# Expert up products with the high and low rows side by side: one product of 512 columns for two of 256

## The edit

The high and low rows are kept side by side in one tile, `xT`, so that one product with the high weights takes both, 512 columns. The sum of the high rows' products is in a bank's left half, that of the low rows in its right half; the product of the low weights with the high rows goes to the left half. A group of two chunks now fills two banks, so four banks hold two groups, and group g uses the banks of group g-2. ScalarE copies the right halves to SBUF (`rest`), VectorE adds the left halves to them (`add_up`), and the relu and its split read that sum from SBUF.

```diff
-        xT_hi = small("xT_hi", [P, KD, W], F32R)
-        xT_lo = small("xT_lo", [P, KD, W], F32R)
+        xT = small("xT", [P, KD, 2, W], F32R)
+        xT_hi, xT_lo = xT[:, :, 0, :], xT[:, :, 1, :]
...
+        h_rest = at("h_rest", [P, KF, W], d_next[0] - KF * W * 4)
+        h_sum = at("h_sum", [P, KF, W], d_next[0])
...
-        hT_bank = [b.rearrange("p (f t) -> p f t", f=2) for b in (bank12[:, 0, :], bank12[:, 1, :], bank3[:, :], bank4[:, :])]
+        hT_bank = [bank12, bank34]
...
-                    if f % 2 == 0 and later(t):
-                        eng.wait_ge(relu_lo_ok[g], t)
+                    if f % 2 == 0 and g >= 2:
+                        eng.wait_ge(sum_ok[g - 2], t + 1)
+                    if f % 2 == 0 and g < 2 and later(t):
+                        eng.wait_ge(sum_ok[g + 2], t)
+                    both = hT_bank[g % 2][:, f % 2, :]
                     for c in range(KD):
-                        eng.matmul(hT_bank[g][:, f % 2, :], w1_hi[:, c, chunk], xT_hi[:, c, :], start=(c == 0), stop=False)
-                        eng.matmul(hT_bank[g][:, f % 2, :], w1_hi[:, c, chunk], xT_lo[:, c, :], start=False, stop=False)
-                        last = eng.matmul(hT_bank[g][:, f % 2, :], w1_lo[:, c, chunk], xT_hi[:, c, :], start=False, stop=(c == KD - 1))
+                        if c == KD - 1:
+                            eng.matmul(both[:, 0:W], w1_lo[:, c, chunk], xT_hi[:, c, :], start=False, stop=False)
+                        last = eng.matmul(both, w1_hi[:, c, chunk], xT[:, c, :, :].rearrange("p a t -> p (a t)"),
+                                          start=(c == 0), stop=(c == KD - 1))
+                        if c < KD - 1:
+                            eng.matmul(both[:, 0:W], w1_lo[:, c, chunk], xT_hi[:, c, :], start=False, stop=False)
...
-                for g in range(KF // 2):
+                def rest(g):
                     eng.wait_ge(upT_done[g], t + 1)
                     if g == 0 and later(t):
                         eng.wait_ge(y_done[1], t)
-                    eng.activation(reluT_hi[:, 2 * g:2 * g + 2, :], hT_bank[g], ACT.Relu).then_inc(relu_hi_ok[g], 1)
+                    eng.activation(h_rest[:, 2 * g:2 * g + 2, :], hT_bank[g % 2][:, :, W:2 * W], ACT.Copy).then_inc(rest_ok[g], 1)
+
+                def relu(g):
+                    eng.wait_ge(sum_ok[g], t + 1)
+                    eng.activation(reluT_hi[:, 2 * g:2 * g + 2, :], h_sum[:, 2 * g:2 * g + 2, :], ACT.Relu).then_inc(relu_hi_ok[g], 1)
+
+                rest(0)
+                for g in range(KF // 2 - 1):
+                    rest(g + 1)
+                    relu(g)
+                relu(KF // 2 - 1)
...
-                for g in range(KF // 2):
+                def add_up(g):
+                    eng.wait_ge(rest_ok[g], t + 1)
+                    eng.tensor_tensor(h_sum[:, 2 * g:2 * g + 2, :], hT_bank[g % 2][:, :, 0:W], h_rest[:, 2 * g:2 * g + 2, :], ALU.add).then_inc(sum_ok[g], 1)
+
+                def split(g):
                     eng.wait_ge(relu_hi_ok[g], t + 1)
-                    eng.scalar_tensor_tensor(out=reluT_lo[:, 2 * g:2 * g + 2, :], in0=hT_bank[g], scalar=0.0,
+                    eng.scalar_tensor_tensor(out=reluT_lo[:, 2 * g:2 * g + 2, :], in0=h_sum[:, 2 * g:2 * g + 2, :], scalar=0.0,
                                              in1=reluT_hi[:, 2 * g:2 * g + 2, :].bitcast(F32),
                                              op0=ALU.max, op1=ALU.subtract).then_inc(relu_lo_ok[g], 1)
+
+                add_up(0)
+                for g in range(KF // 2 - 1):
+                    add_up(g + 1)
+                    split(g)
+                split(KF // 2 - 1)
```

More of the change, by code:

```diff
@@ L314, in attention_moe_solu_kernel @@
         bank12 = ctx.enter_context(nc.psum_tensor("bank12", [P, 2, HALF], F32))
-        bank3 = ctx.enter_context(nc.psum_tensor("bank3", [P, HALF], F32))
-        bank4 = ctx.enter_context(nc.psum_tensor("bank4", [P, HALF], F32))
+        bank34 = ctx.enter_context(nc.psum_tensor("bank34", [P, 2, HALF], F32))
+        bank3, bank4 = bank34[:, 0, :], bank34[:, 1, :]
         bank567 = ctx.enter_context(nc.psum_tensor("bank567", [P, 3, HALF], F32))
@@ L401, in attention_moe_solu_kernel @@
         upT_done = [sem(f"upT_done{g}") for g in range(KF // 2)]
+        rest_ok = [sem(f"rest_ok{g}") for g in range(KF // 2)]
+        sum_ok = [sem(f"sum_ok{g}") for g in range(KF // 2)]
         relu_hi_ok = [sem(f"relu_hi_ok{g}") for g in range(KF // 2)]
```

## The program it belongs to

```python
def _moe_ref(x, modality_id, w_gate, modality_bias, w1, w2):
    N, D = x.shape                      # 4608, 512
    logits = x @ w_gate + modality_bias[modality_id]
    e_idx = np.argmax(logits, axis=1)
    ...
    for e in range(E):                  # 8 experts, w1[e] 512 x 1024, w2[e] 1024 x 512
        mask = e_idx == e
        if not mask.any():
            continue
        h = np.maximum(x[mask] @ w1[e], 0.0)
        out[mask] = gate_w[mask, None] * (h @ w2[e])
    return out.astype(np.float32)
```

## Baseline

| what | value |
|---|---|
| time, median of 3 runs (1125.45 to 2710.25) | 1129.21 us |
| the profiled execution: own time, span | 1130.63 us, 1128.9 us |
| TensorE busy, share of the chain that ended last | 94%, 91% |
| VectorE, ScalarE busy over the span | 48%, 34% |
| mean granted TensorE clock | 0.968 |
| up products L917, L918, L919 | x608 each, 32 to a tile: 19 tiles |
| relu high part, L1189 ScalarE 128x512 | x76, mean 597 ns |
| relu low part, L1492 VectorE 128x512 | x76, mean 691 ns |
| split of down weights, L1509 VectorE 128x2048 | x6 (2 for an expert: three experts are used), median 2290 ns |
| TensorE's waits, 222 to 262 us | 9.8 us for rows' DMA, 1.6 us for L1485 |

### Its profile

How to read it: one execution, slowest core, us unless ns; L and a number is a source line. 1 busy time by engine, 2 the same in 40 slices (tenths; PEclk the granted TensorE clock), 3 DMA queues, 4 the chain that set the end, 5 groups by cost and what they waited for, 6 DMA issues and landing times.

```text
span 1128.9 us, 20391 instructions
## 1 busy us (share of the span) xinstructions
PE 1057.8 (94%) x7378; PEld 921.7 (82%) x7378; DVE 545.3 (48%) x1385; ACT 381.2 (34%) x608; POOL 329.3 (29%) x342
## 2 busy tenths in 40 slices
PE   2699999279999999999999999999999999999998
PEld 1588788169999999999999988888888888888886
DVE  2466467851114111121231216776776677677665
ACT  2455465221124112221332213333433333343333
POOL 1799940336246540011100101211212121121210
PEclk9699899579999999999999999999999999999999
DMA  9999912375114311121111111111111111111110
GB/s 235 208 233 269 300 69 86 158 287 189 47 37 149 94 47 46 37 40 56 46 46 37 47 38 38 46 37 46 37 46 46 37 39 45 46 37 46 44 40 29
DMA packets 42360, 97.77 MB, mean 87 GB/s; under 512 B 11600, under 2 KB 11600, under 8 KB 41808
## 3 DMA queue, kind: packets, MB, share of 16 engines
q1 hardware_dynamic: 19648, 48.76, 15.1%
q0 software_dynamic: 9728, 28.39, 8.2%
q10 hardware_dynamic: 12944, 20.06, 4.8%
HBM read 64.62 MB, written 32.58 MB: 86 GB/s over the span
## 4 chain that ended last, share of the span: by engine, by line
PE 91%; DVE 3%; DMA 2%; POOL 1%; issue 1%; SPq 1%; ACT 1%; ACTq 0%; POOLq 0%; DVEq 0%
PE bank L917 7%; PE bank L918 7%; PE bank L919 7%; PE bank L934 6%; PE bank L933 6%; PE bank L1003 6%; PE bank L938 6%; PE bank L1008 6%; PE bank L984 6%; PE bank L1004 6%; PE bank L980 6%; PE bank L979 6%; PE bank L814 4%; PE bank L788 3%; PE bank L799 3%; PE bank L994 3%
## 5 line engine op out<-in xcount | busy, mean ns | idle before, releaser
L1492 DVE SCALAR_TENSOR_TENSOR reluT_lo<-bank,reluT_hi 128x512 fp32r<-128x512 f32 x76 | 51.9, 691 | 312.6 <-ACT reluT_hi L1189 310.8
L917 PE MATMUL bank<-xT_hi,w_hi 128*128 128x256 f32 x608 | 173.0, 285 | 1.6 <-DVE xT_lo L1485 1.6
L918 PE MATMUL bank<-xT_lo,w_hi 128*128 128x256 f32 x608 | 172.9, 284 | 0.0
L919 PE MATMUL bank<-xT_hi,w_lo 128*128 128x256 f32 x608 | 172.9, 284 | 0.0
L933 PE MATMUL bank<-w_hi,reluT_hi 128*128 128x512 f32 x304 | 120.2, 395 | 0.0
L917 PEld LDWEIGHTS bank<-xT_hi,w_hi 128*128 128x128 f32 x608 | 117.6, 193 | 2.7 <-issue 2.0
L934 PE MATMUL bank<-w_lo,reluT_hi 128*128 128x512 f32 x304 | 118.5, 390 | 0.0
L918 PEld LDWEIGHTS bank<-xT_lo,w_hi 128*128 128x128 f32 x608 | 117.6, 193 | 0.7
L919 PEld LDWEIGHTS bank<-xT_hi,w_lo 128*128 128x128 f32 x608 | 117.6, 193 | 0.0
L1003 PE MATMUL bank<-wout_hi,hidT_hi 128*128 128x512 f32 x288 | 115.1, 400 | 0.7 <-ACT hidT_hi L1271 0.7
L1004 PE MATMUL bank<-wout_lo,hidT_hi 128*128 128x512 f32 x288 | 112.3, 390 | 0.0
(11 more groups left out here) (202 smaller groups left out, 2008.4 us busy)
## 6 DMA issues: line engine op xcount, KB each, us to landing
raw<-in_moe_w_dram SPq DMA_DIRECT2D x6, 2048.0 KB, 9.6
y_slot<-y_res ACTq DMA_DIRECT2D x38, 256.0 KB, 2.1
k_raw<-in_k_dram SPq DMA_DIRECT2D x12, 768.0 KB, 20.3
q_raw<-in_q_dram SPq DMA_DIRECT2D x64, 144.0 KB, 13.1
v_raw<-in_v_dram SPq DMA_DIRECT2D x8, 1152.0 KB
x_tok<-x_pair ACTq DMA_DIRECT2D x4, 2304.0 KB, 9.6
y_slot<-zero_row SPq DMA_DIRECT2D x1, 3584.0 KB, 33.0
win_raw<-in_moe_w_in_dram SPq DMA_DIRECT2D x1, 2048.0 KB, 15.0
```

The source lines that it names most:

```text
L917: eng.matmul(hT_bank[g][:, f % 2, :], w1_hi[:, c, chunk], xT_hi[:, c, :], start=(c == 0), stop=False)
L918: eng.matmul(hT_bank[g][:, f % 2, :], w1_hi[:, c, chunk], xT_lo[:, c, :], start=False, stop=False)
L919: last = eng.matmul(hT_bank[g][:, f % 2, :], w1_lo[:, c, chunk], xT_hi[:, c, :], start=False, stop=(c == KD - 1))
```

## On the chip

New time over old: 1.017, so slower.

The kernel with the change takes 1145.9 us (median of 4 runs, 1145.3 to 1149.7) where the kernel before took 1128.3 us: ratio 1.017, 95% interval 1.014 to 1.021. It is 17.6 us slower. One of the four executions of the kernel before took 2710.25 us; it is in this median and not in the ratio, and without it the median is 1127.5 us. The profiled execution spans 1143.9 us, 15.0 us more than that of before.

A forecast was written before the change was run, and what follows sets the result against it. TensorE, 91% of the chain of waits, was taken as the bound: 1129.2 - 10.3 + 6.6 + 7.0 = 1132.5, with a little better packing 1131.5 us, no change. Range 1122 to 1139 us, with 0.95 on within 2%.

The forecast's parts named there:

- merged products: TensorE's up step: a pair of 256-column products (0.240 us) becomes one of 0.223; 0.54 us a tile, 10.3 us over 19 tiles.
- the three pauses: TensorE waits before up group 2 for sums behind the down-weight split: about 7 us in first tile, 3.3 us twice later.
- half clock after the pauses: TensorE's clock falling after it pauses: mentioned only as a possibility for the range, with no size in the sum.
- the high end of the range: Whole kernel at 1139 us: a fallen TensorE clock after the pauses.
- The low end of the range: Whole kernel at 1122 us: smaller pauses and 0.33 us per pair of 256-column products.
- Plain tiles: Tiles that begin no expert: copy (0.60 us) and sum (0.69 us) fit under group 1 (2.75 us), about 1.3 us spare.
- the strongest way to slower: Copy and sum take over 2.75 us in every tile, costing 1.3 us a tile: 1155 us; slower had chance 0.04.

## Afterwards

### Why the prediction was wrong

The prediction was 1131.5 us, within 1122 to 1139; it was 1145.9 us. The main cause of the loss was foreseen: TensorE pauses three times in the up step, because a group shares its banks with the group two before it, and the sum that frees them stands in VectorE's queue behind the split of a new expert's down weights. Three terms of the sum were wrong, all to the same side: the half clock behind the pauses was left out, the gain of the merged products was taken more than twice too large, and the pauses were 2.2 us too short.

| term | forecast | measured |
|---|---|---|
| the three pauses | +13.6 | +15.8 |
| half clock after the pauses | 0 in the sum | +5.4 |
| merged products | -10.3 | -4.3 |
| sum | +3.3 | +16.9 |

The medians moved by 17.6 us. Of the 0.7 us that are left, 0.5 lie at the edges of the pauses: start to start, less one product each, TensorE loses 16.3 us in them.

1. **The pauses: right in cause and count, 2.2 us short.** The forecast had 7 us in the first tile and 3.3 us in each of the two others; the profile had 8.2, 3.8 and 3.8. Sharing the banks alone, in the kernel before and with its products as they were, gave the same pauses (15.6 us) and 1147.2 us. Taking the first two sums ahead of the split, with all else as changed, took them away and gave 1124.5 us. In the last pause TensorE went on 1.6 us after the split of the weights ended, where 0.8 was forecast: VectorE idles 0.8 us between the split and the next sum, which was counted as nothing. Group 1 was over 0.3 us later than forecast, which leaves 0.5 us more for the pause.

2. **The clock: the term that was left out.** A fallen clock was named as the high end of the range and given no size in the sum. In all three pauses the granted clock fell from 1.00 to 0.50, and the products behind them ran at 0.50 for 5.0, 2.8 and 5.0 us. A chunk of 128 hidden features (eight products) takes 2.56 us there and 1.41 at 1.00, so these 12.8 us do the work of 7.1 and cost 5.7. The stage's start gives 0.4 of that back (an estimate), since there the clock rose 0.8 us earlier after the first up product. That it is a cost apart from the wait was shown by filling the first pause with 34 products that nobody reads: the clock stayed at 1.00, and the first tile took 27.3 us in place of 30.2; 2.3 of these 2.9 us are the clock, and 0.5 is a sum that was ready earlier.

3. **The merged product: right in direction, less than half in size.** The forecast took 0.240 us for two products of 256 columns and 0.223 us for one of 512. The first figure is right. The second came from the distance of two reads that each wait for 24 products, and that distance, 5.35 us, isn't the pace: the starts lie 227 ns apart in the down step, 5.44 us for 24. Why the reads lie closer is open. And in the up step, next to products of 256 columns, those of 512 take 233 to 241 ns, of which the 256 ones give only some back (113 to 118 ns in place of 120 for half of them). One of 512 and one of 256 take 353 ns where three of 256 took 360: a gain of 7 ns and not of 17. The low end of the range had 0.33 us for that pair, which no row gave. A group went from 2.88 to 2.83 us, 0.23 us a tile in place of 0.54. Undone alone in a kernel without pauses, the merged product was worth 3.6 us by the whole times and 4.1 in the stretch from the first y_res to the last. Undone in the changed kernel it was worth 2.8 us from the first up product to the last y_res, because groups that are faster wait longer for the same sum (15.8 us against 14.2). The whole times showed 0.5 us there, which the spread of the stretch ahead of the experts hides.

4. **Plain tiles: right.** Copy and sum fit under the next group in every tile that begins no expert. TensorE has three waits for a sum in the whole run, and the 1155 us named as the strongest way to slower, a wait in every tile, did not come.

The main cause in one sentence: with banks for two groups where there were banks for four, TensorE stops three times for 15.8 us behind a split of weights and works 12.8 us at half clock after that, which costs 5.7 more; of these 21.5 us the merged products give back 4.3.

### What to carry to other kernels

- When a change halves the buffers between two engines, the plain iterations are not the ones to look at. Find the iterations in which the consumer's queue has something long ahead (here 4.5 us of weight splitting, three times), and move the short work that frees the buffer in front of it; that took the loss of 17.6 us away (1124.5 us, the same as before within the noise), and with GpSimd's cast kept out of VectorE's way in the first tile it became a gain of 4.7 us (1122.6 us).
- Here each pause of TensorE, of 3.8 to 8.2 us, cost its own length and 1.3 to 2.3 us for the half clock behind it. Put it into the sum and not into the range.
- Read the pace of products from the distance of their starts, for the size and the neighbours that they will have. A gain of 17 ns a product that rests on a figure 4 ns off is a quarter gone before anything else happens.

### What the runs showed that was not expected

- **The first stretch varies by 9 us.** From the start to the first up product, the profiled executions took 227.2 to 236.2 us, with work that is the same up to there. A difference of a few microseconds between two single executions of this kernel means nothing before that stretch is taken off; with it taken off, the first tile takes 20.1 us before the change, and 20.0, 19.8, 20.0 and 20.2 us in the four kernels in which the sums come first and GpSimd's cast waits.
- **VectorE can stand still behind GpSimd.** With the sums put first but the rest of the first tile pushed back, VectorE's split of the down weights met GpSimd's cast of the next stage's weights and took 7.90 us in place of 4.49, and TensorE waited 5.0 us for what came after. The cast starts when the DMA of its input has landed, so whether the two meet hangs on that too.
- **A product of 512 columns pays for its neighbours.** Behind eight products of 256 columns (120 ns each) those of 512 took 234, 236, 228, 232, 231, 227, 226 and 226 ns. With stationary and moving operands swapped for others the figures stayed, so it is the order and not the place in memory. A similar pattern follows the transposes of 109 ns (224, 231, 236, 228, 233, 230, 227 ns in the kernel before). What in the engine makes it is open. By the Trainium skill, TensorE: Matmul & The Clock Gate, section "Back-to-back issue gap", an isolated product takes N / 2.4 + 2.5 ns, by which 215.8 and 109.2 ns is the estimate here, and a stream with weight loads takes about 131 ns for each product of 512 columns. With a weight load before each, the trace shows 227 ns for 512 columns and 120 for 256, more than either figure, and the measurement decides.
